# Moving SBUF buffers in a fused attention, experts and feed-forward kernel, with every instruction left alone

**Profile.** One profiled execution on the slowest core, in us unless ns is written; L12 is line 12 of the kernel. 1 busy time (PEld: TensorE's weight loads), 2 busy tenths in 40 slices (PEclk: granted clock), 3 DMA queues, 4 the chain that ended last, 5 costly groups with the idle time before them and its releaser, 6 DMA issues.

```text
span 883.5 us, 16856 instructions
## 1 busy us (share of the span) xinstructions
PE 851.1 (96%) x5278; PEld 770.7 (87%) x5278; DVE 407.1 (46%) x827; ACT 247.3 (28%) x514; POOL 405.3 (46%) x315
## 2 busy tenths in 40 slices
PE   5999999799999999999999999999999999999996
PEld 5988888689999999999988998899998899998895
DVE  7888778634543543534335553333332333332221
ACT  2332323121212212221223442223322223232221
POOL 7677887307576644538002233423433422433433
PEclk9999999999999999999999999999999999999999
DMA  6978797363535325163121000100100100000100
GB/s 179 245 227 234 190 254 208 124 209 108 188 109 188 120 105 188 44 252 117 41 60 46 19 19 10 46 19 10 46 18 1 47 24 0 36 0 0 37 1 36
DMA packets 48991, 83.96 MB, mean 95 GB/s; under 512 B 6816, under 2 KB 27040, under 8 KB 48544
## 3 DMA queue, kind: packets, MB, share of 16 engines
q1 hardware_dynamic: 35808, 60.59, 23.0%
q10 hardware_dynamic: 10048, 13.04, 4.6%
q0 software_dynamic: 3072, 9.46, 2.9%
HBM read 65.92 MB, written 17.15 MB: 94 GB/s over the span
## 4 chain that ended last, share of the span: by engine, by line
PE 78%; issue 12%; POOL 4%; DVE 2%; DMA 2%; SPq 1%; POOLq 0%; another core or an unknown queue 0%; ACT 0%; DVEq 0%
PE bank L1484 10%; PE bank L1486 10%; PE bank L1485 10%; PE bank L1596 6%; PE bank L1597 6%; PE bank L1598 6%; PE bank L1615 5%; PE bank L1616 5%; PE bank L1617 5%; PE bank L1509 3%; PE bank L1404 2%; PE bank L1415 2%; PE bank L1370 2%; POOL glo L724 2%; PE bank L1429 2%
## 5 line engine op out<-in xcount | busy, mean ns | idle before, releaser
L724 POOL TENSOR_TENSOR glo<-gf,ghi 128x512 fp32r<-128x512 f32 x96 | 123.7, 1289 | 304.0 <-ACT ghi L1313 303.9
L1094 DVE TENSOR_SCALAR he<-he 128x512 f32<-128x512 f32 x96 | 41.0, 427 | 240.8 <-ACT he L1331 240.7
L1331 ACT ACTIVATE he<-bank 128x512 f32<-128x512 f32 x96 | 57.5, 599 | 253.2 <-PE bank L1598 253.2
L1615 PE MATMUL bank<-wout_hi,ghi 128*128 128x384 f32 x376 | 125.8, 335 | 0.3 <-issue 0.3
L1617 PE MATMUL bank<-wout_hi,glo 128*128 128x384 f32 x376 | 125.8, 335 | 0.0
L1616 PE MATMUL bank<-wout_lo,ghi 128*128 128x384 f32 x376 | 125.8, 335 | 0.0
L1596 PE MATMUL bank<-x2hi,win_hi 128*128 128x512 f32 x288 | 115.5, 401 | 0.0
L1597 PE MATMUL bank<-x2lo,win_hi 128*128 128x512 f32 x288 | 114.1, 396 | 0.0
L1598 PE MATMUL bank<-x2hi,win_lo 128*128 128x512 f32 x288 | 113.5, 394 | 0.0
L1484 PE MATMUL bank<-w_sb,hThi 128*128 x248 | 86.6, 349 | 3.0 <-DVE hTlo L956 1.8
L1486 PE MATMUL bank<-w_sb,hTlo 128*128 x248 | 83.8, 338 | 0.0
(11 more groups left out here) (228 smaller groups left out, 1506.1 us busy)
## 6 DMA issues: line engine op xcount, KB each, us to landing
w_raw_up<-w SPq DMA_DIRECT2D x12, 768.0 KB, 5.9
w_raw_down<-w SPq DMA_DIRECT2D x12, 768.0 KB, 6.8
w_raw<-w SPq DMA_DIRECT2D x24, 256.0 KB
y_rows<-ye ACTq DMA_DIRECT2D x31, 192.5 KB, 2.5
xg<-x_sorted ACTq DMA_DIRECT2D x30, 193.0 KB, 2.9
k_in<-kT SPq DMA_DIRECT2D x48, 96.0 KB
r_in<-rT SPq DMA_DIRECT2D x48, 96.0 KB
kn_in<-kn SPq DMA_DIRECT2D x24, 192.0 KB
```

What stands on the lines that cost most here:

```text
L724: pool.tensor_tensor(glo[f % GS][:, :], gf[f % 2][:, :], ghi[f % GS][:, :].bitcast(F32), ALU.subtract).then_inc(s.g_lo, 1)
L1331: act.activation(he[f % 2][:, :], bank[1 + f % 2][:, :], ACT.Exp).then_inc(s.exp_done, 1)
L1615: pe.matmul(to, ghi[f % GS][:, rows], wout_hi[:, f, :], start=(f == 0), stop=False)
```

**Timings so far.**

| | before |
|---|---|
| median of 3 runs (lowest to highest) | 881.72 us (880.06 to 884.86) |
| profiled execution, span | 883.5 us |
| TensorE matmul busy | 851.1 us, 96%, 5278 matmuls |
| TensorE weight load busy | 770.7 us, 87% |
| VectorE / ScalarE / GpSimd busy | 407.1 / 247.3 / 405.3 us |
| mean granted TensorE clock | 0.994 |
| chain that ended last: PE / issue / POOL / DVE / DMA | 78% / 12% / 4% / 2% / 2% |

**Computes.**

```python
def attn(r, k, v, w, u):                      # (4, 8, 768, 48) each
    for t in range(S):
        kt, vt, rt = (k[:, :, t], v[:, :, t], r[:, :, t])
        cur = np.einsum('bhd,bhe->bhde', u[None] * kt, vt)
        y[:, :, t] = np.einsum('bhd,bhde->bhe', rt, state + cur)
        state = w[None, :, :, None] * state + np.einsum('bhd,bhe->bhde', kt, vt)

def moe(x, w_gate, w1, w2):                   # w1 (8, 384, 1024), w2 (8, 1024, 384)
    logits = x @ w_gate
    expert_idx = np.argmax(logits, axis=1)    # one expert for each token
    probs = softmax(logits)
    for e in range(E):
        mask = expert_idx == e
        out[mask] = probs[mask, e, None] * (np.maximum(x[mask] @ w1[e], 0.0) @ w2[e])

def ff(x, w_in, w_out):                       # w_in (384, 2048), w_out (2048, 384)
    h = x @ w_in
    g = np.where(h > 0.0, h, np.exp(np.minimum(h, 0.0)) - 1.0)
    return g @ w_out
```

**Change tried.** Only places in SBUF change; the instructions, their order, their shapes and their waits stay as they are. The split feed-forward input (`x2hi`, `x2lo`, two of each, 6 KB a partition each) takes the lowest 24 KB behind the small tables. `w_sb`, `w_raw0` and the feed-forward's weights start 24 KB higher. The attention inputs `r_in` to `r_s` and the experts' split x (`xhi`, `xlo`) go into the same low 24 KB. The feed-forward's `xg` and `yf` stay in the arena behind the weights; `hs`, `hThi`, `hTlo`, `he`, `gf`, `ghi` and `glo` start where that arena ends, and `ob` takes the bytes at the beginning of it.

```diff
--- before.py
+++ after.py
@@ -107,11 +107,18 @@
         out_ids = keep("out_ids", [P, 2, SUB], I32)
-        big, big_end = arena(nc, keep_end())
+        low, low_end = arena(nc, keep_end())
+        x2hi, x2lo = [], []
+        for i in range(2):
+            x2hi.append(low(f"x2hi{i}", [P, KD, BT], F32R))
+            x2lo.append(low(f"x2lo{i}", [P, KD, BT], F32R))
+
+
+        big, big_end = arena(nc, low_end())
         w_sb = big("w_sb", [P, 2, 2, 2, PART], F32R)
-        over, over_end = arena(nc, keep_end())
+        over, over_end = arena(nc, low_end())
         w_raw0 = over("w_raw0", [P, 2, 2, 2, PART], F32)
-        later, later_end = arena(nc, keep_end())
+        later, later_end = arena(nc, low_end())
         win_hi = later("win_hi", [P, KD, F2], F32R)
         win_lo = later("win_lo", [P, KD, F2], F32R)
         wout_hi = later("wout_hi", [P, KF2, D], F32R)
@@ -131,14 +138,17 @@
         halves = at("halves", [P, P], F32)
         spread_u = at("spread_u", [P, G, P], F32)
         maskf = at("maskf", [P, C], F32)
-        r_in0_at = at_end()
-        r_in = two(at, "r_in", [P, G, C])
-        k_in0_at = at_end()
-        k_in = two(at, "k_in", [P, G, C])
-        vT_in = two(at, "vT_in", [P, G, C])
-        kn_in = two(at, "kn_in", [P, D])
-        v_in = two(at, "v_in", [P, D])
-        r_s = two(at, "r_s", [P, G, C])
+        ins, ins_end = arena(nc, keep_end())
+        r_in0_at = ins_end()
+        r_in = two(ins, "r_in", [P, G, C])
+        k_in0_at = ins_end()
+        k_in = two(ins, "k_in", [P, G, C])
+        vT_in = two(ins, "vT_in", [P, G, C])
+        x_split_at = ins_end()
+        kn_in = two(ins, "kn_in", [P, D])
+        v_in = two(ins, "v_in", [P, D])
+        r_s = two(ins, "r_s", [P, G, C])
+        assert ins_end() <= low_end()
         k_s = two(at, "k_s", [P, G, C])
         rk = two(at, "rk", [P, G, C])
         kn_s = two(at, "kn_s", [P, H, 64])
@@ -170,13 +180,24 @@
         xlo_first = split_first("xlo_first", [P, KD, P], F32R)
-        ex, ex_end = arena(nc, big_end() + 4 * D * NI)
-        xhi = two(ex, "xhi", [P, KD, P], F32R)
-        xlo = two(ex, "xlo", [P, KD, P], F32R)
+        x_split, x_split_end = arena(nc, x_split_at)
+        xhi = two(x_split, "xhi", [P, KD, P], F32R)
+        xlo = two(x_split, "xlo", [P, KD, P], F32R)
+        assert x_split_at >= keep_end() + 8 * KD * BT and x_split_end() <= low_end()
+
+
+        ff, ff_end = arena(nc, big_end())
+        wout_raw = ff("wout_raw", [P, KF2, D], F32)
+        yf = [ff(f"yf{i}", [P, DY], F32) for i in range(SUB)]
+        xg = two(ff, "xg", [P, DX])
+
+
+        ex, ex_end = arena(nc, ff_end())
         hs = two(ex, "hs", [P, F1])
         hThi = two(ex, "hThi", [P, KF1, P], F32R)
+        hTlo = [ex("hTlo0", [P, KF1, P], F32R)]
         routing_over = ex_end()
-        hTlo = two(ex, "hTlo", [P, KF1, P], F32R)
+        hTlo.append(ex("hTlo1", [P, KF1, P], F32R))
         x_h_end = ex_end()
         ye = two(ex, "ye", [P, DY])
@@ -190,7 +211,7 @@
         assert x_ring_end() <= raws_end()
-        rt, rt_end = arena(nc, max(att_end, x_h_end))
+        rt, rt_end = arena(nc, max(att_end, routing_over))
         iota_e = rt("iota_e", [P, E], F32)
         full_at = rt("full_at", [P, E, NT], F32)
         iota_i = rt("iota_i", [P, NI], F32)
@@ -234,28 +255,17 @@
         assert rt_end() <= raws_at
-        ff, ff_end = arena(nc, big_end())
-        wout_raw = ff("wout_raw", [P, KF2, D], F32)
-        yf = [ff(f"yf{i}", [P, DY], F32) for i in range(SUB)]
-        x2hi = [ff("x2hi0", [P, KD, BT], F32R)]
-        x2lo = [ff("x2lo0", [P, KD, BT], F32R)]
-        x_tiles, x_tiles_end = arena(nc, ff_end())
-        xg = two(x_tiles, "xg", [P, DX])
-        assert x_tiles_end() <= big_end() + 4 * D * NI
-        gs, gs_end = arena(nc, big_end() + 4 * D * NI)
+        gs, gs_end = arena(nc, ff_end())
         he = two(gs, "he", [P, BT])
         gf = two(gs, "gf", [P, BT])
         ghi = [gs(f"ghi{i}", [P, BT], F32R) for i in range(GS)]
         glo = [gs(f"glo{i}", [P, BT], F32R) for i in range(GS)]
-        ob = [gs(f"ob{i}", [P, D], F32) for i in range(SUB)]
         assert gs_end() <= x_h_end
+        outs, outs_end = arena(nc, big_end())
+        ob = [outs(f"ob{i}", [P, D], F32) for i in range(SUB)]
         last_raw, last_raw_end = arena(nc, raws_at)
         win_raw = last_raw("win_raw", [P, KD, F2], F32)
         assert last_raw_end() == raws_end()
-        later_x, later_x_end = arena(nc, raws_at)
-        x2hi.append(later_x("x2hi1", [P, KD, BT], F32R))
-        x2lo.append(later_x("x2lo1", [P, KD, BT], F32R))
-        assert later_x_end() <= raws_end()
         bank = [ctx.enter_context(nc.psum_tensor(f"bank{i}", [P, 512], F32)) for i in range(8)]
```

**Predicted.** The prediction took TensorE to bound the kernel, busy for 851.1 of 883.5 us and without a gap in the feed-forward. Its terms summed to 881.7 + 0 + 0 = 881.7 us, range 879 to 884.5 us.

**Effect.** Run time stayed within half a per cent, down by 0.39%.

The changed kernel takes 877.55 us (median of 7 runs, 876.76 to 880.22) against 882.62 us (7 runs, 880.06 to 884.86) for the kernel before on the same chip. The ratio of the two is 0.9961, with a 95% interval of 0.9946 to 0.9975: faster by 0.39%, or 0.0039 x 882.6 = 3.4 us (2.2 to 4.8). The two medians themselves lie 5.1 us apart, which is a little more than the interval holds, so the sign of the gain is surer than its size. The profiled execution has a span of 878.5 us against 883.5 us.

A forecast was written before the change was run, and what follows sets the result against it.

The forecast's parts named there:

- forecast of a change within 0.5%: Whole kernel: no change forecast, 881.7 us; chance 0.82 within 0.5%, 0.09 faster and 0.09 slower by more.
- the long waits of the attention stage: Attention stage: TensorE's waits of 7.8 us for first scaled keys and 4.4 us for arriving values, tied to semaphores, not places.
- the term for TensorE's pace: Feed-forward matmuls: the pace at which TensorE reads its operands doesn't depend on x2's place; 0 us from moving the buffers.
- The way to the other side: Feed-forward's 400 us: colliding reads of moved x2 and weights stretch start-to-start distances by 2%, adding 8 us, to 890 us.
- 0 +- 1 us for the attention stage: Attention stage: engines working side by side could disturb each other a little more or less, by some tenths of a us.

**Why the prediction was nearly right in its time and wrong in its reason.**

- **Main cause.** The kernel became faster by 0.39% (interval 0.25% to 0.54%) because TensorE, which bounds it, runs the same matmuls at a higher pace when its moving and stationary operands stand at other offsets to each other in the low address bits. A feed-forward block is 336 large matmuls and 12 small ones. TensorE starts one block every 67.93 us instead of 68.27, with all of the 0.34 us in the 144 matmuls that read the split input x2 (33.58 us instead of 33.93), and the feed-forward takes 400.0 us instead of 402.0; the experts take 276.0 us instead of 276.7. These 2.7 us are most of the measured 3.4 (interval 2.2 to 4.8). A kernel with all weights and regions left as before, in which x2 moved by 1,920 and 160 bytes, the feed-forward's g buffers by 1,216 and the h buffers by 3,264, had the same 67.93 us a block. By the whole kernel's time alone that one is not clear of no change (0.9986 of the kernel before, 0.9969 to 1.0003); the cause rests on the block times.
- **What held.** The forecast of a change within 0.5% held; 0.9961 x 882.62 = 879.2 us lies just inside the range of 879 to 884.5 us, but the changed kernel's own median of 877.55 us lies below it. That the time came so near is luck: the sum had 0 where the runs show -2.7 us, and the effect was small. It held that TensorE bounds the kernel and has no gap in the feed-forward, that no instruction or wait changes, and that the long waits of the attention stage stay (7.8 us, and 4.4 us before against 4.5 after).
- **The step that failed** was the term for TensorE's pace: "Two places give one duration, so I expect 0 us from moving them". The forecast took two x2 buffers far apart, read medians of 394 ns and 392 ns, and concluded that the place doesn't matter. There were three faults in it. Each of these medians mixes both places, and they belong to two different products; taken apart, the product of x2's low part has 399 ns in one place and 392 ns in the other. A matmul's duration overlaps with that of the next, so it hides the pace; the distance between starts shows it. And the two old places were no test of other places: blocks of either took 68.27 or 68.28 us. Two equal samples don't show that a third is equal. The term was worth -2.0 us in the feed-forward and -0.7 us in the experts.
- **What the cause is not.** It isn't the region: with x2 72 KB higher, among the weights, blocks took 67.93 us again. It isn't the shift of the weights: with weights and attention inputs moved and everything else put back, blocks took 68.27 us and the kernel 0.999 of the time before (0.997 to 1.001). It isn't the absolute address of x2 either: when the weights were pushed 128 bytes away from an x2 that did not move, its blocks went from 67.93 to 68.10 us, and an x2 that moved along kept 67.90. It isn't one offset alone: moving x2 alone gave 68.33 us, moving the feed-forward's g buffers alone 68.09 to 68.18, both 67.93. x2's move sped up its own product either way (33.93 to 33.64 us a block by itself), but it slowed the product with w_out from 33.36 to 33.72 us as long as the g buffers stayed. The runs moved all g buffers and `ob` together, and all h buffers together, so which of them counts is not shown.
- **The way to the other side** that the prediction named, operand reads that disturb each other and stretch the distances of the feed-forward, looks at the right quantity and has the wrong sign: the feed-forward's distances became 0.5% shorter (402.0 to 400.0 us), not 2% longer. That reads collided in the kernel before, and less after, is not shown.
- **What the Trainium skill says.** SBUF — State Buffer, section "Who interferes with whom", gives TensorE two independent read ports, one for the moving operand and one for the weight load, and says that it never waits on anyone. The runs here show that the two reads are not independent in time: the pace of the same matmul stream depends on the offset between those two operands (with 128 bytes more between x2 and w_in a block took 68.10 us instead of 67.93), and the measurement decides. That the two reads meet somewhere in the memory is the nearest explanation, and it was not shown.
- **Open.** The 0.7 us left of the measured 3.4 is within its interval; of the 5.1 us between the medians 2.4 are left. The prediction's 0 +- 1 us for the attention stage is not settled either. The stage ahead of the second expert tile took 171.4 to 173.8 us in the four profiled kernels with low attention inputs, and 173.4 to 176.0 us in the four with the old ones. One execution each, and the ranges overlap. The granted clock differs too: from 100 to 130 and from 130 to 200 us it was 0.94 and 0.98 in the kernel before and in the changed one, but 1.00 and 1.00 in the execution that had the 171.4 us (attention inputs and weights moved, the rest put back). Between before and changed, 176.0 and 173.8 us, the clock makes no difference. A gain of up to some 2 us there is neither shown nor ruled out. Why 0 is a good offset for x2, and why the product with w_out then needs the g buffers 1,216 bytes further on, stays open too.

**What to carry to other kernels.**

In a kernel that TensorE bounds without gaps, compare start-to-start distances or the number of matmuls in a fixed window, not durations: 402.0 against 400.0 us for one stream was hidden behind medians of 394 and 397 ns. Shifting a buffer by some hundred bytes against its partner operand is a cheap trial, worth 0.5% of the feed-forward and 0.3 to 0.4% of the kernel here, but the offsets of all products in the stream act together, so try them together and read the period of the loop. When a layout is changed for another reason, keep the low address bits of the operands, or look at the pace again: 128 bytes off cost 1.9 us in the experts.

**What the runs showed of the hardware that was not expected.**

- TensorE's rhythm repeats exactly. Kernels with the same low-bit offsets, run on two chips and with buffers 72 KB apart, had the same block time to 0.01 us (67.93 in three kernels, 68.27 in two), at full granted clock. Each kernel was profiled in one execution, so the scatter of the whole kernel, 880.06 to 884.86 us, was not traced; nothing of it shows in these loops.
- The best pace seen for 512-column matmuls with x2 is 1.81 / 8 = 0.226 us, the one at the old offset 1.87 / 8 = 0.234 us; in the loop with w_out the means are 33.58 / 144 = 0.233 and 33.93 / 144 = 0.236 us. The Trainium skill, TensorE: Matmul & The Clock Gate, section "Back-to-back issue gap", gives about 216 ns for an isolated gap at 512 columns with the clock up. For a stream of weight loads and matmuls the section gives about 131 ns. No stretch here reached either, and the measurement decides.
- The pace of one kind of matmul depends on the operands of the other kind in the stream: with only x2 and the h buffers moved, the 192 matmuls with w_out, whose operands had not moved, took 33.72 us a block instead of 33.36.
- 128 bytes between the experts' split x and their weights cost 277.9 - 276.0 = 1.9 us, nearly as much as the whole gain of the feed-forward, and all of it in the product that reads the split x.
